# Attention and two expert layers in one kernel: other spacing of the gate's normalisation, halves of the first keys and queries, new orders of work

**Profiler page.** The page is one execution under the profiler, slowest core; times in us unless marked ns, Lnnn a source line. Parts: engine busy times, 40 slices in busy tenths (PEclk is TensorE's granted clock), DMA queues, the critical chain, the costliest instruction groups (busy, mean ns, idle before and its releaser), DMA issues.

```text
span 1107.5 us, 20424 instructions
## 1 busy us (share of the span) xinstructions
PE 1093.6 (99%) x6698; PEld 999.1 (90%) x6698; DVE 754.5 (68%) x1327; ACT 480.6 (43%) x1069; POOL 444.8 (40%) x486
## 2 busy tenths in 40 slices
PE   7999999999999999999999999999999999999998
PEld 5888999999997889989899899999899899998997
DVE  7999743453277887776866768667676767768664
ACT  6888765664565223533323323333233233333331
POOL 7899700001044424352542625335343443524420
PEclk9999999999999999999999999999999999999999
DMA  5433102001001110110111011110110201102002
GB/s 123 110 94 93 67 31 76 1 22 56 0 20 39 38 58 20 58 50 28 58 38 57 19 57 57 38 57 19 57 57 26 69 19 57 57 19 63 14 1 86
DMA packets 66061, 52.78 MB, mean 48 GB/s; under 512 B 32608, under 2 KB 54112, under 8 KB 66016
## 3 DMA queue, kind: packets, MB, share of 16 engines
q1 hardware_dynamic: 65728, 52.20, 15.7%
q10 hardware_dynamic: 288, 0.01, 0.0%
HBM read 49.83 MB, written 2.36 MB: 47 GB/s over the span
## 4 chain that ended last, share of the span: by engine, by line
PE 95%; DVE 2%; issue 1%; POOL 1%; SPq 1%; DMA 0%; ACT 0%; POOLq 0%; DVEq 0%
PE ps_y L1528 40%; PE ps_h L1528 32%; PE ps_g L1528 13%; PE ps_o L1528 4%; PE ps_p L1570 2%; PE ps_s L1544 2%; PE ps_s L1528 1%; PE ps_y L1763 0%; POOL prob L627 0%; PE ps_t L1508 0%; PE ps_t L1520 0%; DVE acc L1406 0%; PE ps_g L1763 0%; PE ps_t L1513 0%; DMA mem_nat<-in_M_prev_dram 0%
## 5 line engine op out<-in xcount | busy, mean ns | idle before, releaser
L695 POOL TENSOR_TENSOR h<-u,p 128x256 f32<-128x256 f32 (+1 forms) x64 | 56.9, 889 | 424.9 <-DVE u L1263 424.9
L1286 DVE SCALAR_TENSOR_TENSOR zl<-h,zh 128x256 fp32r<-128x256 f32 (+1 forms) x256 | 201.6, 805 | 7.1 <-ACT zh L938 7.1
L1528 PE MATMUL ps_y<-w2c_h,zh 128*128 128x512 f32 x512 | 200.4, 391 | 0.0
L1528 PE MATMUL ps_y<-w2c_l,zh 128*128 128x512 f32 x512 | 199.6, 390 | 0.0
L1528 PE MATMUL ps_y<-w2c_h,zl 128*128 128x512 f32 x512 | 199.3, 389 | 0.0
L938 ACT ACTIVATE zh<-h 128x256 fp32r<-128x256 f32 (+1 forms) x256 | 107.1, 442 | 137.1 <-POOL h L695 58.1
L749 ACT ACTIVATE s<-ps_h 128x256 f32<-128x256 f32 (+1 forms) x64 | 26.3, 411 | 291.7 <-PE ps_h L1528 291.7
L1528 PEld LDWEIGHTS ps_y<-w2c_h,zl 128*128 128x128 f32 x512 | 96.1, 188 | 20.3
L1528 PEld LDWEIGHTS ps_y<-w2c_h,zh 128*128 128x128 f32 x512 | 96.2, 188 | 19.2
L1528 PEld LDWEIGHTS ps_y<-w2c_l,zh 128*128 128x128 f32 x512 | 96.2, 188 | 18.6
L1528 PE MATMUL ps_h<-xbh,w1c_h 128*128 128x320 f32 x320 | 98.9, 309 | 0.0
(11 more groups left out here) (248 smaller groups left out, 2962.0 us busy)
## 6 DMA issues: line engine op xcount, KB each, us to landing
rc<-in_moe_w_dram SPq DMA_DIRECT2D x64, 512.0 KB, 3.6
out_dram<-acc SPq DMA_DIRECT2D x9, 256.0 KB, 2.0
q_nat<-in_q_dram SPq DMA_DIRECT2D x16, 128.0 KB, 2.6
k_nat<-in_k_dram SPq DMA_DIRECT2D x16, 128.0 KB, 2.7
v_nat<-in_v_dram SPq DMA_DIRECT2D x16, 128.0 KB, 2.4
raw<-in_moe_w_in_dram SPq DMA_DIRECT2D x8, 256.0 KB, 3.0
raw<-in_moe_w_out_dram SPq DMA_DIRECT2D x8, 256.0 KB, 3.1
raw<-in_moe_w_in_dram SPq DMA_DIRECT2D x1, 2048.0 KB, 8.6
```

Of the source, the lines that this page charges most:

```text
L695: pool.tensor_tensor(h22[:, 0:n], u3[:, 0:n], p5[:, 0:n], ALU.add).then_inc(h22_done, 1)
L1286: dve.scalar_tensor_tensor(out=z_place(u, quarter, 1), in0=rows[:, 0:n], scalar=0.0, in1=z_place(u, quarter, 0).bitcast(F32), op0=ALU.max, ...
L1528: last = pe.matmul(dst, a[x], b[y], start=start and i == 0, stop=stop and i == 2)
```

**Starting point.**

| what | value |
|---|---|
| time, median of 3 (lowest to highest) | 1110.81 us (1109.83 to 1111.54) |
| profiled execution: its time, its span | 1109.35 us, 1107.5 us |
| PE busy | 1093.6 us (99%) |
| DVE busy | 754.5 us (68%) |
| ACT busy | 480.6 us (43%) |
| POOL busy | 444.8 us (40%) |
| granted TensorE clock | 1.00 throughout |
| chain that ended last | PE 95%, DVE 2% |
| PE busy in 0 to 10, 10 to 15, 15 to 20, 20 to 25, 25 to 30 us | 6.43, 4.63, 3.88, 3.96, 4.34 us |

**Reference program.**

```python
# q, k, v: (2, 8, 576, 64), M_prev: (2, 8, 64, 64), z_prev: (2, 8, 64), beta: (8,)
scores = where(causal, -1e9, q @ k.T / sqrt(64));  a = exp(scores - max);  a /= a.sum(-1) + 1e-9
q_p = where(q > 0, q, exp(q) - 1) + 1
mem_out = (q_p @ M_prev) / (q_p . z_prev + 1e-6)
g = 1 / (1 + exp(-beta))
x = g * mem_out + (1 - g) * (a @ v)                    # -> 1152 tokens x 512

h = x @ w_in                                           # 512 -> 2048
x = (max(h, 0) + log1p(exp(-|h|))) @ w_out             # -> 512

logits = x @ w_gate;  P = exp(logits - logits.max())   # 1152 x 8
for _ in range(8):                                     # the gate's normalisation
    P /= P.sum(1) + 1e-9
    P /= P.sum(0) + 1e-9
    P *= 1152 / 8
out = sum over e of P[:, e] * (max(x @ w1[e], 0) @ w2[e])   # 8 experts, 512 -> 1024 -> 512
```

**Patch.** The eight column sums, which stood behind (1, T3), (2, T0), (2, T3), (3, T1), (4, T0), (4, T2), (5, T1), (6, T0), stand behind (1, T1), (2, T0), (3, T1), (4, T0), (4, T3), (5, T1), (6, T0), (7, T0): seven units instead of six. ScalarE scales the first expert's sum in (half 2, units 0 and 1) instead of (half 1, unit 3) and (half 2, unit 0), and TensorE gets a wait for the last column sum's reading before the loop over experts. In the first pair the keys are issued by ScalarE's queue instead of the sync engine's, ahead of one (not two) load of beta; the first 256 columns of queries and keys are transposed and split first ("half") and the first two score steps wait for those only. The full steps ("first") then do the other 256 columns, in other PSUM banks. Six instead of twelve fill matmuls ("awake") are issued, and in the first pair the split of the dense layer's weights ("weights") moves forward on ScalarE and GpSimd. All the order lists change.

```diff
@@ the order lists (the loop's lists are reordered too)
 PE_FIRST = [
-    ("early", 0), ("early", 1), ("early", 2), ("early", 3), ("first", 0), ("first", 1), ("first", 2), ("qk", 0),
-    ("qk", 1), ("awake", 0), ("awake", 1), ("awake", 2), ("qk", 2), ("awake", 3), ("qk", 3), ("awake", 4),
+    ("early", 0), ("early", 1), ("early", 2), ("early", 3), ("half", 0), ("half", 1), ("first", 0), ("first", 1),
+    ("first", 2), ("qk", 0), ("qk", 1), ("awake", 0), ("awake", 1), ("qk", 2), ("qk", 3), ("awake", 2),
...
 ACT_STEPS = [
-    ("exp", 2), ("exp", 3), ("parts", -1), ("item", 0), ("relu", 0), ("exp", 4), ("phi", 0), ("exp", 5), ("item", 1),
+    ("exp", 2), ("exp", 3), ("parts", -1), ("item", 0), ("relu", 0), ("phi", 0), ("exp", 4), ("exp", 5),
...
 ACT_FIRST = [
-    ("gate", 0), ("first", 0), ("first", 1), ("relu0", 0), ("phi0", 0), ("first", 2), ("exp", 0), ("exp", 1),
+    ("half", 0), ("gate", 0), ("phi0", 0), ("half", 1), ("relu0", 0), ("first", 0), ("weights", 0), ("first", 1),
+    ("exp", 0), ("first", 2), ("exp", 1), ("exp", 2), ("exp", 3), ("exp", 4), ("exp", 5), ("first", 3), ("phi", 0),
...
 DVE_FIRST = [
-    ("gate", 0), ("first", 0), ("first", 1), ("phi0", 1), ("first", 2), ("max", 0), ("max", 1), ("phi0", 3),
+    ("half", 0), ("gate", 0), ("half", 1), ("phi0", 1), ("max", 0), ("first", 0), ("max", 1), ("first", 1),
...
 POOL_FIRST = [
-    ("split0", 0), ("phi0", 2), ("split0", 1), ("eps", 0), ("eps", 1), ("phi0", 4), ("norm", 0), ("norm", 1),
+    ("split0", 0), ("phi0", 2), ("split0", 1), ("split0", 2), ("phi0", 4), ("eps", 0), ("eps", 1), ("norm", 0),
+    ("norm", 1), ("norm", 2), ("eps", 2), ("norm", 3), ("weights", 0), ("norm", 4), ("norm", 5), ("eps", 3),
...
@@ gate
-    SK_AT = [(1, "T3"), (2, "T0"), (2, "T3"), (3, "T1"), (4, "T0"), (4, "T2"), (5, "T1"), (6, "T0")]
+    SK_AT = [(1, "T1"), (2, "T0"), (3, "T1"), (4, "T0"), (4, "T3"), (5, "T1"), (6, "T0"), (7, "T0")]
...
-                    i = k if u == 3 else TA + k
+                    i = k if u == 0 else TA + k
...
-                        scales = isinstance(s, int) and (s, u) in ((1, 3), (2, 0))
+                        scales = isinstance(s, int) and (s, u) in ((2, 0), (2, 1))
...
             expert(0, True, False)
+            pe.wait_ge(sk, 8 * SK - 3)
             with pe.Fori(1, E - 1) as e:
@@ first keys from ScalarE's queue, beta once
+            for h in range(2):
+                act.dma_start(k_nat[:, 0:NT, h * D:(h + 1) * D],
+                              k3[h:h + 1, 0:NT * P, :].rearrange("o (j p) d -> p (o j) d", p=P)).then_inc(ld_k0, 16)
+            act.dma_start(beta_all[:, :], b2.broadcast_to([P, H])).then_inc(ld_beta, 16)
@@ halves (ScalarE; VectorE has prep_half_lo likewise)
+            def prep_half_hi(item):
+                act.wait_ge(f_ready, item + 1)
+                if item == 0:
+                    last = copy(qh[:, 0, 0:2 * P], (ps_t, ps_o)[item][:, 0:2 * P], scale=SCALE)
+                else:
+                    last = copy(kh[:, 0, 0:2 * P], (ps_t, ps_o)[item][:, 0:2 * P])
+                last.then_inc(f_hi, 1)
@@ TensorE
+            def prep_half(item):
+                pe.wait_ge((ld_q0, ld_k0)[item], 32)
+                for j in range(2):
+                    last = pe.transpose((ps_t, ps_o)[item][:, j * P:(j + 1) * P], (q_nat, k_nat)[item][:, j, :],
+                                        ident[:, :])
+                last.then_inc(f_ready, 1)
...
-                pe.wait_ge(t_lo, 5 * pair + (8 if t == NS - 1 else 7))
+                if isinstance(pair, int) and pair == 0 and t < 2:
+                    pe.wait_ge(f_lo, 2)
+                else:
+                    pe.wait_ge(t_lo, 5 * pair + (8 if t == NS - 1 else 7))
...
-                        keep_awake(2, ps_o)
+                        keep_awake(1, ps_o)
```

More of the change, by code:

```diff
@@ L20 @@
 PE_STEPS = [
[L21 to L24, removed]
+    ("qk", 2), ("prep", 0), ("memory", -1), ("qk", 3), ("values", (-1, 0)), ("prep", 1), ("pt", 0),
@@ L25 @@
+    ("values", (-1, 1)), ("qk", 4), ("pt", 1), ("values", (-1, 2)), ("values", (-1, 3)), ("values", (-1, 4)),
+    ("prep", 2), ("pt", 2), ("qk", 5), ("qk", 6), ("pt", 3), ("prep", 3), ("memory", 0), ("pt", 4), ("pt", 5),
+    ("values", (0, 0)), ("values", (0, 1)), ("prep", 4), ("pt", 6), ("pt", 7),
 ]
 PE_FIRST = [
-    ("early", 0), ("early", 1), ("early", 2), ("early", 3), ("first", 0), ("first", 1), ("first", 2), ("qk", 0),
-    ("qk", 1), ("awake", 0), ("awake", 1), ("awake", 2), ("qk", 2), ("awake", 3), ("qk", 3), ("awake", 4),
@@ L29 @@
-    ("first", 3), ("awake", 5), ("qk", 4), ("pt", 0), ("first", 4), ("prep", 0), ("pt", 1), ("pt", 2), ("memory", 0),
-    ("prep", 1), ("values", (0, 0)), ("pt", 3), ("prep", 2), ("pt", 4), ("qk", 5), ("qk", 6), ("values", (0, 1)),
-    ("prep", 3), ("pt", 5), ("pt", 6), ("prep", 4), ("pt", 7),
+    ("early", 0), ("early", 1), ("early", 2), ("early", 3), ("half", 0), ("half", 1), ("first", 0), ("first", 1),
+    ("first", 2), ("qk", 0), ("qk", 1), ("awake", 0), ("awake", 1), ("qk", 2), ("qk", 3), ("awake", 2),
@@ L32 @@
+    ("first", 3), ("qk", 4), ("first", 4), ("pt", 0), ("prep", 0), ("pt", 1), ("awake", 3), ("awake", 4), ("pt", 2),
+    ("awake", 5), ("prep", 1), ("memory", 0), ("values", (0, 0)), ("pt", 3), ("prep", 2), ("values", (0, 1)),
+    ("pt", 4), ("qk", 5), ("pt", 5), ("prep", 3), ("qk", 6), ("pt", 6), ("pt", 7), ("prep", 4),
 ]
 ACT_STEPS = [
-    ("exp", 2), ("exp", 3), ("parts", -1), ("item", 0), ("relu", 0), ("exp", 4), ("phi", 0), ("exp", 5), ("item", 1),
-    ("exp", 6), ("parts", 0), ("exp", 7), ("parts", 1), ("exp", 8), ("x", -1), ("item", 2), ("parts", 2),
@@ L36 @@
-    ("parts", 3), ("weights", 0), ("exp", 9), ("item", 3), ("parts", 4), ("parts", 5), ("exp", 10), ("item", 4),
-    ("x", 0), ("parts", 6),
+    ("exp", 2), ("exp", 3), ("parts", -1), ("item", 0), ("relu", 0), ("phi", 0), ("exp", 4), ("exp", 5),
+    ("parts", 0), ("item", 1), ("exp", 6), ("exp", 7), ("parts", 1), ("exp", 8), ("weights", 0), ("item", 2),
+    ("x", -1), ("parts", 2), ("parts", 3), ("item", 3), ("exp", 9), ("parts", 4), ("parts", 5), ("exp", 10),
+    ("x", 0), ("item", 4), ("parts", 6),
@@ L45 @@
+    ("exp", 0), ("first", 2), ("exp", 1), ("exp", 2), ("exp", 3), ("exp", 4), ("exp", 5), ("first", 3), ("phi", 0),
+    ("exp", 6), ("first", 4), ("relu", 0), ("parts", 0), ("item", 0), ("parts", 1), ("exp", 7), ("parts", 2),
+    ("item", 1), ("exp", 8), ("item", 2), ("parts", 3), ("x", 0), ("parts", 4), ("parts", 5), ("item", 3),
+    ("exp", 9), ("exp", 10), ("parts", 6), ("item", 4),
 ]
 DVE_STEPS = [
-    ("max", 2), ("parts", -1), ("item", 0), ("sum", 1), ("max", 3), ("phi", 1), ("sum", 2), ("item", 1), ("max", 4),
@@ L48 @@
-    ("parts", 0), ("phi", 3), ("parts", 1), ("sum", 3), ("x", -1), ("item", 2), ("max", 5), ("keep", 0), ("parts", 2),
-    ("parts", 3), ("max", 6), ("sum", 4), ("item", 3), ("parts", 4), ("parts", 5), ("item", 4), ("x", 0), ("sum", 5),
-    ("parts", 6),
+    ("max", 2), ("parts", -1), ("item", 0), ("sum", 1), ("max", 3), ("phi", 1), ("parts", 0), ("sum", 2),
+    ("item", 1), ("max", 4), ("phi", 3), ("parts", 1), ("sum", 3), ("item", 2), ("max", 5), ("x", -1), ("parts", 2),
+    ("parts", 3), ("keep", 0), ("sum", 4), ("item", 3), ("parts", 4), ("parts", 5), ("max", 6), ("item", 4),
@@ L51 @@
+    ("x", 0), ("sum", 5), ("parts", 6),
 ]
 DVE_FIRST = [
-    ("gate", 0), ("first", 0), ("first", 1), ("phi0", 1), ("first", 2), ("max", 0), ("max", 1), ("phi0", 3),
-    ("max", 2), ("keep0", 0), ("sum", 0), ("sum", 1), ("max", 3), ("first", 3), ("max", 4), ("first", 4),
-    ("parts", 0), ("sum", 2), ("phi", 1), ("item", 0), ("sum", 3), ("parts", 1), ("parts", 2), ("item", 1),
-    ("phi", 3), ("keep", 0), ("item", 2), ("max", 5), ("parts", 3), ("sum", 4), ("max", 6), ("parts", 4), ("item", 3),
@@ L57 @@
-    ("parts", 5), ("sum", 5), ("x", 0), ("item", 4), ("parts", 6),
+    ("half", 0), ("gate", 0), ("half", 1), ("phi0", 1), ("max", 0), ("first", 0), ("max", 1), ("first", 1),
+    ("phi0", 3), ("max", 2), ("first", 2), ("keep0", 0), ("sum", 0), ("max", 3), ("sum", 1), ("first", 3),
+    ("max", 4), ("first", 4), ("sum", 2), ("phi", 1), ("parts", 0), ("item", 0), ("parts", 1), ("parts", 2),
+    ("sum", 3), ("keep", 0), ("item", 1), ("phi", 3), ("parts", 3), ("item", 2), ("sum", 4), ("parts", 4),
@@ L58 @@
+    ("max", 5), ("parts", 5), ("item", 3), ("max", 6), ("x", 0), ("item", 4), ("sum", 5), ("parts", 6),
 ]
 POOL_STEPS = [
-    ("eps", 1), ("norm", 1), ("norm", 2), ("norm", 3), ("eps", 2), ("phi", 2), ("norm", 4), ("norm", 5), ("eps", 3),
+    ("eps", 1), ("norm", 1), ("norm", 2), ("norm", 3), ("eps", 2), ("phi", 2), ("eps", 3), ("norm", 4), ("norm", 5),
     ("eps", 4), ("phi", 4), ("norm", 6), ("norm", 7), ("split", 0), ("norm", 8), ("split", 1), ("eps", 5),
@@ L64 @@
 POOL_FIRST = [
-    ("split0", 0), ("phi0", 2), ("split0", 1), ("eps", 0), ("eps", 1), ("phi0", 4), ("norm", 0), ("norm", 1),
```

(64 more changed lines are left out.)

**Outcome.** The kernel needs nearly the same time, 0.28% less.

The changed kernel took 1106.99 us (median of 10 runs, 1106.47 to 1107.57); the kernel before, beside it, took 1109.82 us (median of 10, 1109.26 to 1111.81). The ratio is 0.9972 with a 95% interval of 0.9962 to 0.9982, so the change made the kernel faster by 0.28%. The profiled execution took 1106.8 us, with a span of 1105.0 us against 1107.5 us.

The account below looks back on a forecast made before the run. TensorE was taken to bound the kernel, busy 1093.6 of 1107.5 us, so only its waits could be won. 1110.8 us less 1.8 (gate) and 0.4 (first pair), 0 for the loop, gave 1108.6 us, range 1105.8 to 1110.6 us.

Parts of the forecast that it names:

- the forecast side: Whole kernel: faster by over 0.2%, chance 0.49; within 0.2% had 0.42, slower by over 0.2% had 0.09.
- the three terms: Savings counted: 1.8 us at the third column sum, 0.4 us in the first pair, 0 in the attention loop.
- That step of the prediction: Third column sum, unit 2: with only one sum left there, TensorE's 1.79 us wait goes, 1.8 us won.
- all other sums would be at least as far apart as before: Column sums ahead of the experts: the others keep at least their old spacing; nothing counted for the last sum.
- the gate's term: Column sums ahead of the experts: TensorE's idle 1.79 us before the third sum goes, 1.8 us won.
- In the loop hardly anything can be won: Attention loop: TensorE is idle only 0.31 us in 40 us, so new orders count 0.
- 0.4 us won in the first pair: First pair: six fill matmuls fewer and better orders filling some of about 3 us idle TensorE time, 0.4 us.
- The prediction's first half: Start of the first pair: keys from a second queue and halves of 256 columns start scores about 0.5 us earlier.
- would wait for their transfer: First pair, ScalarE: dense weights land at about 10.5 us, so the first exponential stays near 11.31 us.
- The starting point: Time of the kernel before, from which the savings were subtracted: 1110.8 us.
- The strongest rival: Attention loop: VectorE or GpSimd 0.4 us late in seven pairs costs 2.8 us, 1111.6 us; slower by over 0.2%: 0.09.

Follow-up runs that it names:

- the gate's part alone: Kernel before with only the changed column-sum places, the scaling in half 2 and TensorE's wait ahead of the expert loop: 1107.61 us, ratio 0.9979.
- the new attention with the old gate: The changed kernel with the column-sum places and scaling put back as before: 1110.2 us, ratio 0.9999.

**Why the prediction came out as it did.**

The forecast was 1108.6 us, from 1110.8 us less 1.8 us at the gate, 0.4 us in the first pair and nothing in the attention's loop, with a range of 1105.8 to 1110.6 us. The measured 1106.99 us lies in the range and on the forecast side, but of the three terms only the gate's was right. That 2.2 us were forecast and 2.8 us came is partly luck: 0.4 us expected in the first pair did not come, and the loop gave what was not expected.

**The main cause is the gate's spacing.** With the gate's part alone the kernel took 1107.61 us against 1109.84 us, 2.2 of the 2.8 us of the whole change; with the gate alone put back, the rest of the change took 1110.2 us, no different from before (ratio 0.9999, 0.9990 to 1.0008). The second and third column sums had stood three output tiles apart. VectorE was held 2.41 us in a split that takes 0.48 us when GpSimd is still, and could not bring the rows in time: TensorE sat idle 1.79 us. After the change the same split takes 2.43 us and the rows come no sooner behind it, but their sum stands at 395.15 us, after they have long been ready. That step of the prediction (one sum in that unit, the wait goes, 1.8 us) held: TensorE is busy 39.95 us between 360 and 400 us instead of 38.21 us, and the lowest runs lie 1.83 us apart (1107.35 against 1109.18 us). That the late rows come from the slow split is read from the trace (the 1.93 us that it lost cover the 1.79 us); no run took the GpSimd work away. The prediction also said that all other sums would be at least as far apart as before; the fourth and fifth stand three tiles apart instead of four, and no wait came of it.

**What the gate's term left out is the clock behind the wait.** The prediction priced the wait at its own length. Two executions, of kernels with the same loop and gate, leave the 1.79 us wait within 0.01 us of each other. In one the granted clock stays at 1.00; in the other it is 0.71, 0.50 and 0.93 in the next three windows of 2 us, and that one is 1.50 us behind at the next column sum. With the wait kept and TensorE given 14 small fill matmuls in its first 0.54 us, no run of eleven lay over 1109.45 us; without them nine of eleven did. So the wait cost 1.8 us always and 1.5 us more in some executions. In the kernel before itself the fall was not seen in a profiled execution, but the mean clock of its runs bears it out: of 33 runs all eleven over 1110.7 us have 0.998 or less and the eight lowest have 1.00, while with the gate's part alone no run is under 0.999. Over the 17 runs before at a mean clock of 1.00 the gate's part gains 1.99 us instead of 2.2 us, so the falls explain about half of what the median moved beyond the wait's length. The other 0.2 us, and why the clock fell in nine of eleven runs of the new attention with the old gate and only in some of the kernel before, stay open. The Trainium skill, page "TensorE: Matmul & The Clock Gate", section "Part 1: The HAM clock gate", says that the clock knows a full and a half rate and nothing between, and that one kernel differs from run to run in where it changes; by that rule, the traces agree (the windows of 0.71 and 0.93 stand on either side of one at 0.50).

**"In the loop hardly anything can be won" was wrong.** The prediction read the idle time of TensorE in two windows, 0.31 us in 40 us, as all that could be won. With the new loop orders alone the three turns of two pairs took 30.02, 29.99 and 29.36 us instead of 30.48, 30.41 and 29.45 us, and the attention ended 0.87 us earlier (134.93 against 135.80 us). Idle time explains only a part of it: after the whole change the three turns hold 0.28 us of it instead of 0.59 us, while they are 1.01 us shorter. The other 0.7 us stand in the profile as busy time, on as many matmuls (266 in the first turn, 30.17 us before and 29.89 us after). So a busy share near 100% was no floor. Which of the exchanged pieces does it is not shown. In the time the gain shows in the lowest runs (1108.42 against 1109.18 us), while the medians are within the noise (ratio 0.9993, 0.9984 to 1.0003): five of the ten runs have a mean clock of 0.998, and the profiled one of these shows the fall at the gate. Between a kernel with the gate's part alone (1107.61 us) and the whole change (1106.99 us) the loop is by the traces the only part left that gains.

**"0.4 us won in the first pair" was wrong.** With the first pair's part alone the kernel took 1109.87 us (ratio 1.0004, 0.9995 to 1.0014) and its attention ended 0.33 us later, in an execution that can differ by 0.2 us from the next. The prediction's first half held: it wanted the scores 0.5 us earlier, and they start at 8.24 to 8.55 us instead of 9.06 us in four of five executions, though at 9.00 us in the profiled one of the whole change, where the fill matmuls at the start took longer. It also foresaw that ScalarE, which now splits the dense layer's weights ahead of the first exponential, would wait for their transfer and keep that exponential near 11.31 us: it waited 1.44 to 2.06 us, and the exponential stands at 11.02 to 11.28 us. What failed is that 0.4 us were counted nevertheless, from fewer fill matmuls and better orders. The high part of the second half of the keys also stands behind the weights' split on ScalarE, so TensorE waited 1.55 to 2.23 us for the low part, the fill matmuls that were left waited with it, and behind that wait its granted clock fell to half (0.50 in 12 to 14 or 14 to 16 us in three executions, 0.58 and 0.56 in the fourth). With thirteen fills that do not wait, the clock stayed at 1.00 and the attention ended at 134.80 us against 134.93 to 135.16 us; the time (1106.78 us) does not resolve it.

**The starting point was 1.0 us high.** The three runs given had a median of 1110.81 us, the ten beside the result 1109.82 us. From 1109.8 us the same sum would have given 1107.6 us.

The strongest rival, VectorE or GpSimd late in every pair (1111.6 us), did not come about: the pairs became shorter though VectorE is busier in the same 40 us of the loop (38.55 against 37.55 us). Its price was also short of its own terms: 1108.6 us and 2.8 us make 1111.4 us, and without the first pair's 0.4 us it is 1111.8 us.

**What to carry to other kernels.**

When a bound engine waits on a helper that is merely late, moving the point of use costs nothing and needs no faster helper. Look for where two steps of a serial side chain stand closest, and for what slows the helper just there. Multiply every wait in a loop by its turns before calling it small, and do not take TensorE's busy time for a floor: new orders shortened it on the same matmuls. And price a wait of TensorE at its length and, where the runs fall into two groups, look behind it at the granted clock, since a few cheap matmuls in the wait can win back what the clock costs (here a median of 1108.9 us against 1110.2 us). Such matmuls must not stand behind the wait that they are to fill.

**What the runs showed of the hardware that was not expected.**

A single wait of 1.79 us, between stretches in which TensorE was wholly busy, was enough for the granted clock to fall to half in one profiled execution and not in another that came out of it at the same moment, at a cost of 1.50 us; fourteen bf16 matmuls of 56 columns, 0.54 us in all, kept all eleven runs out of the upper group. And a VectorE instruction of 0.48 us took 2.43 us beside a GpSimd subtraction of 2.65 us that had started 0.58 us ahead of it.
